# First head's queries copied ahead of the second head's work, and the stacks' main transfers ahead of the tails

**Trace summary.** How to read it: one execution, slowest core, us unless ns; L and a number is a source line. 1 busy time by engine, 2 the same in 40 slices (tenths; PEclk the granted TensorE clock), 3 DMA queues, 4 the chain that set the end, 5 groups by cost and what they waited for, 6 DMA issues and landing times.

```text
span 786.1 us, 16122 instructions
## 1 busy us (share of the span) xinstructions
PE 774.0 (98%) x5234; PEld 579.9 (74%) x5234; DVE 466.4 (59%) x903; ACT 461.7 (59%) x877; POOL 187.8 (24%) x249
## 2 busy tenths in 40 slices
PE   8999999999999999999999999999998999999997
PEld 7777777777777777777777777777433888888886
DVE  5766666666666666666667666664514645454444
ACT  5776676766767666676666766663204644343433
POOL 5340422404225042250422513000000660000000
PEclk9999999999999999999999999999999999999999
DMA  8528855383553835538356363939999301010101
GB/s 228 134 65 258 241 136 125 91 206 76 134 129 87 204 78 132 132 86 203 80 131 129 89 143 83 311 111 402 362 410 407 99 1 54 0 54 4 51 38 43
DMA packets 79334, 112.92 MB, mean 144 GB/s; under 512 B 46400, under 2 KB 48448, under 8 KB 77760
## 3 DMA queue, kind: packets, MB, share of 16 engines
q1 hardware_dynamic: 79136, 112.16, 49.8%
q10 hardware_dynamic: 160, 0.26, 0.1%
HBM read 71.37 MB, written 4.72 MB: 97 GB/s over the span
## 4 chain that ended last, share of the span: by engine, by line
PE 94%; DMA 3%; SPq 1%; DVE 1%; issue 0%; ACT 0%; DVEq 0%
PE banks L521 24%; PE banks L584 22%; PE banks L617 20%; PE banks L1717 19%; DMA w_gv<-in_moe_w_val 3%; PE banks L1654 2%; PE banks L1650 2%; PE banks L1573 1%; PE banks L1104 1%; PE banks L1611 1%; SPq L1518 1%; PE banks L1147 1%; DMA q_in<-in_q 1%; PE banks L1125 1%; PE banks L651 1%
## 5 line engine op out<-in xcount | busy, mean ns | idle before, releaser
L584 PE MATMUL banks<-k_stack,q_stack 128*128 128x384 f32 x960 | 275.7, 377 | 2.1 <-DVE q_stack L803 1.7
L774 ACT COPY pt<-banks 128x384 f32<-128x384 f32 x288 | 138.2, 480 | 152.9 <-PE banks L521 152.8
L521 PE MATMUL banks<-ident,probs 128*128 128x128 f32 x1296 | 219.5, 278 | 0.4 <-ACT probs L746 0.3
L521 PEld LDWEIGHTS banks<-ident,probs 128*128 128x128 f32 x1296 | 156.5, 140 | 67.8 <-issue 41.9
L746 ACT ACTIVATE probs<-banks,neg_max 128x1152 f32<-128x1152 f32 x144 | 175.9, 1221 | 7.5 <-DVE neg_max L843 3.0
L617 PE MATMUL banks<-pt,v_in 128*64 128x320 f32 (+1 forms) x1152 | 167.3, 417 | 0.1
L584 PEld LDWEIGHTS banks<-k_stack,q_stack 128*128 128x128 f32 x960 | 148.2, 192 | 3.2 <-ACT k_stack L388 2.0
L839 DVE TENSOR_REDUCE row_max<-banks 128x1 f32<-128x384 f32 x144 | 80.1, 556 | 116.9 <-PE banks L584 115.4
L832 DVE TENSOR_REDUCE row_max<-banks 128x1 f32<-128x768 f32 x144 | 136.7, 949 | 2.7 <-PE banks L584 2.1
L617 PEld LDWEIGHTS banks<-pt,v_in 128*64 128x64 f32 x1152 | 72.0, 136 | 57.2 <-issue 24.9
L353 POOL TENSOR_TENSOR k_hi<-k_lo,one 128x512 fp32r<-128x512 f32 (+1 forms) x45 | 37.2, 826 | 280.6 <-ACT k_lo L692 262.9
(11 more groups left out here) (200 smaller groups left out, 667.6 us busy)
## 6 DMA issues: line engine op xcount, KB each, us to landing
weights<-in_moe_w SPq DMA_DIRECT2D x7, 2048.0 KB, 11.2
v_in<-in_v SPq DMA_DIRECT2D x16, 576.0 KB, 4.0
k_in<-in_k SPq DMA_DIRECT2D x30, 288.0 KB, 4.8
k_stack<-k_hi SPq DMA_DIRECT2D x30, 288.0 KB, 3.6
k_stack<-k_lo SPq DMA_DIRECT2D x30, 288.0 KB, 3.3
q_in<-in_q SPq DMA_DIRECT2D x14, 512.0 KB, 4.7
slots_of_four<-in_moe_w SPq DMA_DIRECT2D x12, 512.0 KB, 10.4
q_stack<-q_hi SPq DMA_DIRECT2D x30, 144.0 KB, 3.3
```

The lines of the kernel that those rows point to most:

```text
L521: last = nc.tensor.transpose(tbank[:, bank, cols], src, ident[0:rows, 0:rows])
L584: last = nc.tensor.matmul(scores[:, bank, 0:CH], q_stack[at.par][:, h, order, cols], k_stack[at.par][:, h, keys], start=(x == 0), stop=(x ...
L774: nc.scalar.copy(pt_out(at, e), pt_from(at, e)).then_inc(out_by_act, 1)
```

**Starting point.**

- median of 3 runs: 786.46 us (785.42 to 786.79)
- profiled execution: 788.01 us, span 786.1 us
- TensorE matmul busy: 774.0 us, 98%
- VectorE, ScalarE, GpSimd busy: 59%, 59%, 24%
- granted TensorE clock, mean: 1.0
- chain that ended last, TensorE: 94%
- chain that ended last, transfers: 3%

**Task.**

```python
batch, n_heads, seq, head_dim = (4, 8, 1152, 64)
q_pool = q.reshape(B, H, S // factor, factor, D).mean(axis=3)      # factor 2: 576 queries
scores = scale * np.matmul(q_pool, k.transpose(0, 1, 3, 2))
scores = scores - np.max(scores, axis=-1, keepdims=True)
attn = np.exp(scores)
attn = attn / (np.sum(attn, axis=-1, keepdims=True) + 1e-09)
return np.matmul(attn, v).astype(np.float32)
...
x = _moe_ref(x=x, **moe_kwargs)
return _moe2_ref(x=x, **moe2_kwargs)
```

**Change tried.** VectorE copies the first head's first query tile into the stack, and makes the low halves of the second head's keys, before it waits for the second head's queries and works on them. In the transfers of later pairs, the four that carry the last 64 queries of the second head are issued after the second head's six others and have a semaphore of their own. TensorE waits for that one at tile t = 8; ScalarE and SyncE wait for it wherever they waited for the two others. The number of transfers and their bytes are the same.

```diff
-    stacked = [[sem(f"stacked{i}_{h}") for h in range(2)] for i in range(2)]
+    stacked = [[sem(f"stacked{i}_{h}") for h in range(3)] for i in range(2)]
...
-    HEAD_DMAS = (2 + 4, 2 + 8)
+    HEAD_DMAS = (2 + 4, 2 + 4, 4)
...
-    def stack(queue, at, ahead, heads=(0, 1)):
+    def stack(queue, at, ahead):
 
         par = (at.pair + ahead) % 2
-        for h in heads:
+        for h in range(2):
             rows = slice(D * h, D * h + D)
             for half, (ksrc, qsrc) in enumerate(((k_hi, q_hi), (k_lo, q_lo))):
...
                 for order, to in ((0, dst), (1, other)):
-                    if h == 0:
-                        queue.dma_start(q_words[par][to, h, order, 0:SQ],
-                                     qsrc[rows, :]).then_inc(stacked[par][h], 16)
-                    else:
-                        queue.dma_start(q_words[par][to, h, order, 0:NF * P],
-                                     qsrc[rows, 0:NF * P]).then_inc(stacked[par][h], 16)
-                        queue.dma_start(q_words[par][to, h, order, SQ:SQ + TAIL],
-                                     qsrc[rows, NF * P:SQ]).then_inc(stacked[par][h], 16)
+                    cols = slice(0, SQ if h == 0 else NF * P)
+                    queue.dma_start(q_words[par][to, h, order, cols], qsrc[rows, cols]).then_inc(stacked[par][h], 16)
+        rows = slice(D, 2 * D)
+        for half, qsrc in enumerate((q_hi, q_lo)):
+            for order in range(2):
+                to = slice(D, 2 * D) if half != order else slice(0, D)
+                queue.dma_start(q_words[par][to, 1, order, SQ:SQ + TAIL],
+                                qsrc[:, :].bitcast(FP32)[rows, NF * P:SQ]).then_inc(stacked[par][2], 16)
...
             if t < 2 and c == 0 and at.pair > 0:
                 pe.wait_ge(stacked[at.par][t], stack_done(at, 0, t))
+            elif t == 2 * NF and c == 0 and at.pair > 0:
+                pe.wait_ge(stacked[at.par][2], stack_done(at, 0, 2))
...
-            for h in range(2):
+            for h in range(3):
                 engine.wait_ge(stacked[(at.pair + ahead - 1) % 2][h], stack_done(at, ahead - 1, h))
...
         first_queries(dve, nc.vector, 0, 0, P, 1, q_hi_v, q_parts_v)
+        first_query_out(0)
+        first_keys_low(3, 1, slice(0, NK))
         dve.wait_ge(q_loaded[0], 32)
         first_queries(dve, nc.vector, 0, 1, P, 2, q_hi_v, q_parts_v)
-        first_query_out(0)
-        first_keys_low(3, 1, slice(0, NK))
```

**After the run.** The edit hardly moved the run time (-0.13%).

The changed kernel takes 785.18 us (median of 22 runs, 784.27 to 786.33) and the kernel before, timed beside it, 786.3 us (785.2 to 788.07). The ratio is 0.9987, 95% interval 0.9981 to 0.9992: 1.0 us less, with 0.6 and 1.5 us as bounds (the ratio's bounds times 786.3).

What follows compares the result with a forecast made beforehand. The prediction took TensorE, busy 98% of the span, as the bound. Its terms, -1.2 for the earlier start, +0.3 at the third tile and -0.3 for the transfers, summed to -1.2 us, or 785.3 us, range 784.4 to 786.2.

Steps and rivals of the forecast that it cites:

- the early copy: Kernel start: copying the first head's queries sooner lets the first scores start near 7.5, not 8.74 us; 1.2 us gained.
- the order of the transfers: Second pair's stacks: the second head's main transfers no longer stand behind tails, so TensorE's 0.3 us wait goes; later pairs nothing.
- the give-back at the third tile: TensorE's third tile of transposes, due at 15.9 us, waits some 0.3 us for GpSimd's query parts.
- GpSimd would be 0.8 us later: First pair: GpSimd waits for VectorE's later query operations, so its query parts end near 16.1, not 15.3 us.
- the lead survives to the end: Late in the kernel: the weights' transfers start when TensorE gets there, so the 1.2 us gained is kept.
- The way to a slower time: Third tile and second pair's first key copy: GpSimd's 0.8 us delay stalls TensorE about 1.7 us in all; 786.7 us.

Runs made afterwards that it cites:

- the kernel before with fast matmuls: Kernel before with four unused identity matmuls added on TensorE behind its first transposes, to fill its wait; 785.56 us against 786.1 us, ratio 0.9995.

**Why the time was right and the sum behind it was not.**

The forecast was 785.3 us, 0.15% less, and 785.18 us was measured, ratio 0.9987. The total was met in part by luck: of its terms the early copy, 1.2 less 0.3 us, brought nothing that the times show by itself, and the order of the transfers, put at 0.3 us, brought about 0.9 us.

The main cause of the gain is the order of the transfers. TensorE used to stand at the second tile of the second pair until the last of ten transfers of the second head had landed, four of which, the last 64 queries, it needs only seven tiles later; now six have to land. With this part alone the kernel took 0.9988 of the time of before (interval 0.9979 to 0.9997), as good as the 0.9987 of both parts, and with the early copy alone it gained nothing that shows (1.0000, 0.9992 to 1.0009). With GpSimd delayed by 1.1 us and the early copy in both, the new order took 785.82 us and the old 786.88 us, which points the same way. In the traces without that delay the wait was 0.27 us in the kernel before, 0.83 us with the early copy alone and 0.43 us in the kernel before with fast matmuls, and none with the new order. These waits are smaller than the 0.9 us measured for the part, but within its bounds (0.2 to 1.7 us); no run here resolves the difference, nor what the early copy adds to the new order.

Step by step:

- That the early copy gains 1.2 us of start, on the path: as an event it was right. The scores started at 7.54 us with the copy moved alone, for a forecast of 7.5. As a gain in time it is the step that failed: 1.2 less 0.3 us was to reach the end, and the time with the copy alone did not move (785.99 against 786.1 us, at most 0.6 us less by the interval). The traces show two places where TensorE stands still for what it gained. The first is the third tile of transposes, where it waits for GpSimd's query parts: with fast matmuls, scores that began 1.56 us apart (8.61 in the kernel before, 7.05 us in the changed one) were 0.27 us apart at 18 us. The second is the second pair's second tile, where the wait for the transfers was 0.27 us before and 0.83 us with the copy alone.
- That the give-back at the third tile is 0.3 us: mis-sized for fast matmuls. It was 1.02 us in the changed kernel's trace, where matmuls at the fast rate bring TensorE there sooner than in the earlier trace, with 522 ns where the fast rate has 338. In the trace of the copy alone, whose matmuls were slow until 11.2 us, TensorE's loads waited 0.37 us there, near the forecast.
- That GpSimd would be 0.8 us later: wrong, its query parts ended no later. VectorE's subtraction for the second head's keys was put ahead of the query operations, but it ran from 6.94 to 7.70 us, for the most part in time that VectorE had spent waiting for the queries, so GpSimd began at 8.45 us where it had begun at 8.35. With the copy alone and slow matmuls it did begin 0.46 us later, at 8.81. But its run became shorter, and the query parts ended at 14.90 us in the changed kernel and at 15.28 with the copy alone, 15.30 before. It used to meet that subtraction: its second operation took 0.97 us, in all three traces with VectorE's old order, and takes 0.46 us in all five with the new. In the changed kernel the first transfer was issued at 25.35 us, before at 26.08. By the Trainium skill, "SBUF — State Buffer", section "Who interferes with whom", a VectorE instruction with two inputs in SBUF contends with a GpSimd instruction that reads SBUF; these durations agree.
- That the transfers' order is worth 0.3 us and only in the second pair: the place was right. From the second pair's key transposes to the weights it is 516.94 to 516.99 us in every trace, so the later pairs give nothing. The size was taken from one trace in which TensorE came late: the wait was 0.27 us where TensorE would have started that tile at 41.55 us, and 0.83 and 0.43 us where it would have at 39.84 and 39.73. It also moves with the transfers: in these three traces the matmul that waits for them came 14.5 to 15.7 us after the first was issued. The rest of the measured 0.9 us stays open.
- That the lead survives to the end: right. The chance differences of the weights' stage, 49.79 to 51.14 us with no relation to the change, are larger than the lead, but the ratio over 22 runs of each kernel (0.9981 to 0.9992) shows that it is kept.
- The way to a slower time, GpSimd's delay reaching TensorE in full, did not come about, since GpSimd ended its query parts no later than before. As a mechanism it has support: a delay of 1.1 us put into GpSimd made the kernel 0.12% slower with the old order of transfers, not clear of noise by itself, and 0.16% slower with the new, and with the new order a wait of 0.68 us for the transfers came back.

The early start's value and the give-back at the third tile were missed for one reason. The start was reckoned by TensorE's own chain from one trace, in which TensorE ran slowly until 14 us and so hid the second chain: VectorE's query parts, then GpSimd's 17 us nearly without a pause, then the transfers. That chain follows TensorE only in part: over the six traces without the added delay the scores' start moved by 2.0 us (7.05 to 9.02 us) and the issue of the first transfer by 0.7 us (25.35 to 26.08 us). The new order shortens what comes behind, from 14.3 to 15.7 us between the first transfer and the scores that wait for it to 13.7 us in the one trace that shows it.

**What to carry to other kernels.**

Before an engine's start is moved up, follow the other chain that it will meet next, here GpSimd, busy from 8.4 to 25.4 us, and the transfers behind it, and take its end as the bound; the gain is what is left between the two. Where one wait covers several transfers, issue those that are needed last behind the others and give them a semaphore of their own. And when two profiled spans differ by more than the medians (3.6 against 1.1 us here), compare a stretch in which both programs are the same before reading the difference as the change's.

**Unexpected in the hardware.**

- The first matmuls ran at two rates in different executions, even where the programs are still the same: 128x384 in 522 or 338 ns, with the fast rate coming at about 5, 8, 11 or 14 us. The column of the granted clock read 1.00 from the start all the same, because the first clock record in the trace stands only where the rate turns fast (14.5 us before, 5.6 us after) and a stretch without records reads as full. Once a slow stretch is on record: with the transfers' order alone changed, two transposes took 0.38 us at 6 us, TensorE then stood still for 2.55 us, and from 9.0 to 12.4 us the granted clock was 0.51 (the lower level, 1.2 GHz) and the first six score matmuls took 2.24 us. The longer pause of VectorE's old order can thus cost rate as well; it was seen once, and no time here isolates it.
- A GpSimd operation over 128x128 took 0.97 us beside VectorE's subtraction of 128x576 from SBUF, and 0.46 us without it; the subtraction took 0.90 and 0.76 us.
- The weights' stage took 49.8 to 51.1 us in eight executions, 1.3 us of spread that follows neither part of the change; its cause is open.
